# The scores' level of 16 moved from VectorE's masked copies to ScalarE's rectangles, and the first tile's x split behind its last y

## The chip, the core and the metric

The kernel runs on one core of one Trainium2 chip. The metric is device time in microseconds (us) of one execution. Names of the engines: PE is TensorE (matrix products), DVE is VectorE, ACT is ScalarE, POOL is GpSimd, SP is SyncE, which issues most DMAs here. The five run their own programs in order and wait for each other through semaphores.

## The reference

```python
for t in range(S):                       # 768 positions, 4 x 8 heads of 48
    state = f[t][:, None] * state + k[t] (x) v[t]        # f = sigmoid(f_logit)
    y[t] = q[t] @ state
x = y as (3072 tokens, 384)
out = sum over 4 experts of p_e * (relu(x @ w1[e]) @ w2[e])
result = ((out @ m2w1) * (out @ m2w2)) @ w3 @ w_out
```

All of it is float32. A decaying linear attention is followed by a mixture of four experts and a gated block.

## The kernel before, in words

The 3072 tokens are six tiles of 512 (t = 0 to 5). A tile of attention has 4 head pairs, cut into 8 groups of 64 positions. Inside a group the 64 x 64 score matrix is built by levels of size 1, 2, 4, 8, 16 and 32 (LEVELS): at a level of size s, each block of 2s positions has a rectangle in which its first s keys meet its last s queries. `level` on PE computes 64-key products into two PSUM banks (a = 0, 1, for the two heads of a pair), `scale` on DVE multiplies q and k by the decays for the next level, and `select` takes the rectangles out of the banks into the array `scores`. For the levels of 1 to 16 `select` is done by DVE as two masked copies (COPY_PREDICATED, one for each a). For the level of 32, whose rectangle is one of 32 keys at partition 0 and one at partition 64, ACT does it with plain copies (two for each bank).

Behind the levels come, for each half of the heads (two pairs), `turn_k` (PE transposes k, ACT copies it), `update` (PE, ACT copies into `states`), then `state` (DVE: seven or eight steps of faded = state * f, states = states + faded, one after the other, seven in tile 0), `diag_set` (DVE writes the diagonals of the scores) and `y`: PE multiplies q with the states, then the scores with v. `y_out` copies y to the array yT and sends it by small DMAs to x_raw (tiles 0 and 1) or to DRAM. `x_split` makes x into a high part (ACT, CAST x_hi) and a low part (DVE, x_lo), in three pieces kt = 0, 1, 2 of 128 features; the experts' products read both.

Tile 0 is worked in two units, pairs 0 and 1 and pairs 2 and 3 (halves h = 0 and h = 1), side by side; tiles 1 to 5 are one unit each. Beside tile 0 PE has only `w34` (the product w3 @ w_out in 8 columns of blocks, 16 matmul records each, L1173) to fill its time. From then on, the experts' products (`first`, `second`, 9 matmuls for a step, L1076 to L1078) are interleaved with the attention of tiles 1 to 5, and behind these there are the experts and the gated block alone.

One list STEPS, made by generators, orders the work: every engine walks through the same list and takes what is its own. So the place of an entry in the list is its place in the queue of each engine that has a part in it. Of tile 0, `attention` yields after each piece, and adds the x_split of kt = 0 soon behind the y of half 0, and the other two behind the y of half 1. Half 0 lies in features 0 to 191, so that kt = 0 is complete with it.

SP holds the loads of tile 1's f, q and k (`unit_load`, 448 KB for one plane and half) at steps 9 and 12 of the first part, three loads each time. For tiles 2 to 5 one of the six loads comes with each level of the tile before (`plane_load`), behind a wait for that level.

PSUM banks for the attention are taken in turn from 5 (from 3 as soon as the experts run). A bank is free when its reader, DVE or ACT, has counted its semaphore (`bank_free`).

Of the kernel before, what the change touches and what calls it, by code (L numbers as in the profile page):

```python
# [14 lines left out]
HALF = P // 2  # L15
# [18 lines left out]
def build(nc, att_in, v_in, qn_in, kn_in, probs, w1, w2, m2w1, m2w2, w3T, w_out, masks_in, eye_in, ident_in, outT):  # L34
# [21 lines left out]
    NL = len(LEVELS)  # L56
    S_ALL = U_ALL * FT
# [27 lines left out]
    with ExitStack() as ctx:  # L85
# [77 lines left out]
        def unit_parts(t, p0, p1, steps):  # L163
# [6 lines left out]
            for li in range(NL):  # L170
                steps.append(("level", t, p0, p1, li))
                steps.append(("scale", t, p0, p1, li))
                if 0 < t < NT - 1:
                    steps.append(("plane_load", t + 1, li % NHALF, (0, 2, 1)[li // NHALF]))
                if cut_up:
                    yield "level"
                steps.append(("select", t, p0, p1, li))
                if p0 == 0:
                    for c in ({4: (0, 1)} if t == 0 else {3: (0, 1), 5: (2, 3)}).get(li, ()):
                        steps.append(("diag_mult", t, c))  # L180
                    if li == (5 if t == 0 else 4):
                        for c in (0, 1):
                            steps.append(("diag_sum", t, c))
                            steps.append(("diag_load", t, c + 2))
                yield "selected"
# [37 lines left out]
        def attention(steps):  # L223

            later, part = [], 0
            for t in range(NT):
# [3 lines left out]
                while waiting or live:  # L230
# [4 lines left out]
                    for unit in list(live):  # L235
                        while later and later[0][0] <= part:
                            steps.extend(later.pop(0)[1])
                        did = next(unit, "end")
                        if did == "end":
                            live.remove(unit)  # L240
                            continue
                        part += 1
                        if t == 0 and did == "y":
                            later.append((part + 1, [("x_split", t, 0)]))
                        elif t == 0 and did == "tile":
                            later.append((part, [("x_split", t, 1), ("x_split", t, 2)]))
                        yield t, did
# [14 lines left out]
        def first_part(steps, att):  # L262
            weights = first_weights(steps)
            for step in count():
# [8 lines left out]
                if step in (9, 12):  # L273
                    steps.append(("unit_load", 1, step // 12))
# [184 lines left out]
        def selected_value(t, li, a):  # L459
            return 2 * (NL - 1) * t + 2 * li + a + 1  # L460
# [58 lines left out]
        def bank_free(use):  # L519
# [3 lines left out]
            if what == "level":  # L523
                p0, _, li, a = rest
                if li == NL - 1:
                    return corner_copied[lane(p0)], 4 * t + 2 * a + 2
# [76 lines left out]
        def sync_program(eng):  # L603
            w = Waits(eng)

            def plane_load(t, h, plane):
                if t >= 2:
                    for half in range(NHALF):
                        w.wait_ge(y_state_done[half], t - 1)

                    w.wait_ge(level_done[0], level_value(t - 1, 2 * (0, 2, 1).index(plane) + h))
# [23 lines left out]
            for what, *index in STEPS:  # L635
                if what == "unit_load":
                    unit_load(*index)
                elif what == "plane_load":
# [155 lines left out]
        def act_program(eng):  # L794
# [3 lines left out]
            for what, *index in STEPS:  # L798
# [6 lines left out]
                elif what == "select" and index[-1] == NL - 1:  # L805
# [3 lines left out]
                    w.wait_ge(selected[ln], selected_value(t, li - 1, 1))  # L809
                    for a in range(2):  # L810
                        bank = banks[bank_of["level", t, p0, p1, li, a]][:, :].rearrange("p (g i) -> p g i", i=size)
                        for b in range(2):
                            keys, groups = slice(64 * b, 64 * b + size), slice(p0 * NC, p1 * NC)
                            eng.copy(scores[keys, groups, a, size:2 * size], bank[keys, groups, :]).then_inc(corner_copied[ln], 1)
# [86 lines left out]
        def dve_program(eng):  # L901
# [57 lines left out]
            for what, *index in STEPS:  # L959
# [10 lines left out]
                elif what == "select" and index[-1] < NL - 1:  # L970
# [93 lines left out]
        def pe_program(eng):  # L1064
# [65 lines left out]
            def y(t, h):  # L1130
# [21 lines left out]
                w.wait_ge(selected[ln], selected_value(t, NL - 2, 1))  # L1152
                w.wait_ge(corner_copied[ln], 4 * t + 4)
# [150 lines left out]
```

## Time and profile before

| what | value |
|---|---|
| median of 3 runs | 1304.33 us (1302.16 to 1310.38) |
| profiled execution, its own time | 1303.2 us |
| its span in the trace | 1301.1 us |
| PE busy | 1268.4 us of the span, 97% |
| DVE, ACT, POOL busy | 515.2, 336.9, 296.2 us |
| chain that ended last | PE 92%, DVE 4%, issue 2%, ACT 1% |

The span is the trace from its first to its last instruction; 2.1 us of the execution's own time lie around it. The second of the busy figures says how little of the time is not PE's: 32.7 us of the span.

### The profile page before, as it was taken

The numbers are of one execution on the slowest core, as the hardware profiler recorded it, in microseconds if no ns is written. First come the engines' busy times: TensorE is split into PE (matmuls) and PEld (weight loads), VectorE is DVE, ScalarE is ACT, GpSimd is POOL, SyncE is SP. The second block draws the span as 40 slices with busy tenths as digits, with TensorE's granted clock in tenths as the row PEclk, the third lists the DMA queues.
The fourth block names the chain that finished last, engine by engine and source line by source line (L and its number), as shares of the span: only waits on it lengthen the run. The fifth ranks groups of instructions, "written<-read, shape, count | busy, mean of one in ns | idle before, by whom it ended". The sixth has DMA issues, their size and how long they took to land.

```text
span 1301.1 us, 26218 instructions
## 1 busy us (share of the span) xinstructions
PE 1268.4 (97%) x11842; PEld 1030.3 (79%) x11842; DVE 515.2 (40%) x699; ACT 336.9 (26%) x560; POOL 296.2 (23%) x219
## 2 busy tenths in 40 slices
PE   8889999999899899999999999999999999999998
PEld 5557878788787788888888888888888888888887
DVE  5645555664674766322222222222221232222222
ACT  1232433414314313212211221122223222222221
POOL 2214423314424320003111321132314301001000
PEclk9989999999899999999999999999999999999999
DMA  9944535336335312102221322142423010010000
GB/s 292 244 143 140 163 104 163 114 112 194 85 114 175 107 60 82 54 32 102 82 81 57 129 81 81 57 130 82 129 81 121 25 49 25 25 49 25 25 25 25
DMA packets 57519, 125.65 MB, mean 97 GB/s; under 512 B 5760, under 2 KB 30464, under 8 KB 57408
## 3 DMA queue, kind: packets, MB, share of 16 engines
q1 hardware_dynamic: 57280, 123.78, 30.0%
q8 instruction: 93, 1.52, 0.5%
q10 hardware_dynamic: 128, 0.20, 0.1%
q14 instruction: 18, 0.15, 0.0%
HBM read 97.96 MB, written 24.43 MB: 94 GB/s over the span
## 4 chain that ended last, share of the span: by engine, by line
PE 92%; DVE 4%; issue 2%; ACT 1%; SPq 0%; DMA 0%; POOL 0%; DVEq 0%
PE hps L1076 12%; PE acc L1076 12%; PE hps L1078 12%; PE hps L1077 12%; PE acc L1078 12%; PE acc L1077 12%; PE ring L1100 5%; PE acc L1173 3%; PE ring L1078 3%; PE ring L1076 3%; PE ring L1077 3%; DVE faded L954 1%; DVE states L957 1%; PE ring L1147 1%; PE ring L1161 1%
## 5 line engine op out<-in xcount | busy, mean ns | idle before, releaser
L1036 DVE SCALAR_TENSOR_TENSOR h_lo<-hps,h_hi 128x512 fp32r<-128x512 f32 x192 | 132.6, 691 | 424.8 <-ACT h_hi L891 424.8
L1076 PE MATMUL hps<-x_hi,w_half_hi 128*128 128x512 f32 x720 | 284.8, 396 | 1.7 <-DVE h_lo L1036 1.6
L1078 PE MATMUL hps<-x_hi,w_half_lo 128*128 128x512 f32 x720 | 280.9, 390 | 1.3 <-issue 1.3
L1077 PE MATMUL hps<-x_lo,w_half_hi 128*128 128x512 f32 x720 | 280.6, 390 | 0.0
L891 ACT ACTIVATE h_hi<-hps 128x512 fp32r<-128x512 f32 x192 | 114.9, 598 | 588.7 <-PE hps L1078 588.6
L1076 PE MATMUL acc<-h_hi,w_half_hi 128*128 128x512 f32 x576 | 227.6, 395 | 0.0
L1077 PE MATMUL acc<-h_lo,w_half_hi 128*128 128x512 f32 x576 | 224.9, 390 | 0.0
L1078 PE MATMUL acc<-h_hi,w_half_lo 128*128 128x512 f32 x576 | 224.8, 390 | 0.0
L767 POOL TENSOR_TENSOR w_half_lo<-raw,w_half_hi 128x768 fp32r<-128x768 f32 x72 | 133.8, 1863 | 217.7 <-ACT w_half_hi L883 217.7
L1076 PEld LDWEIGHTS hps<-x_hi,w_half_hi 128*128 128x128 f32 x720 | 135.2, 188 | 32.9 <-issue 2.3
L1078 PEld LDWEIGHTS hps<-x_hi,w_half_lo 128*128 128x128 f32 x720 | 135.3, 188 | 28.4
L1077 PEld LDWEIGHTS hps<-x_lo,w_half_hi 128*128 128x128 f32 x720 | 135.4, 188 | 27.1
L786 POOL TENSOR_TENSOR x<-weighted,x 128x512 f32<-128x512 f32 x54 | 72.8, 1377 | 276.6 <-DVE weighted L1062 276.6
L1076 PEld LDWEIGHTS acc<-h_hi,w_half_hi 128*128 128x128 f32 x576 | 108.7, 189 | 22.9
L1078 PEld LDWEIGHTS acc<-h_hi,w_half_lo 128*128 128x128 f32 x576 | 108.6, 188 | 22.9
L1077 PEld LDWEIGHTS acc<-h_lo,w_half_hi 128*128 128x128 f32 x576 | 108.8, 189 | 22.0
L919 DVE TENSOR_TENSOR fqk<-fqk 112x2048 f32<-112x2048 f32 (+1 forms) x35 | 74.2, 2120 | 60.1 <-PE ring L1100 57.2
L1100 PEld LDWEIGHTS ring<-fqk 48*64 48x64 f32 (+1 forms) x4384 | 66.2, 130 | 24.2 <-issue 21.9
L1100 PE MATMUL ring<-fqk 48*64 48x32 f32 (+1 forms) x4384 | 71.4, 216 | 7.9 <-issue 7.2
L791 POOL TENSOR_TENSOR x_lo<-x_raw,x_hi 128x512 fp32r<-128x512 f32 x18 | 23.1, 1288 | 195.6 <-ACT x_hi L856 195.6
L761 POOL TENSOR_TENSOR fqk<-fqk 112x256 f32<-112x256 f32 (+5 forms) x35 | 23.1, 660 | 168.3 <-DVE fqk L919 168.3
L883 ACT CAST w_half_hi<-raw 128x768 fp32r<-128x768 f32 x72 | 59.7, 830 | 2.4 <-issue 2.4
(87 smaller groups left out, 1265.6 us busy)
## 6 DMA issues: line engine op xcount, KB each, us to landing
raw<-w SPq DMA_DIRECT2D x32, 768.0 KB, 4.6
fqk<-att_in SPq DMA_DIRECT2D x36, 448.0 KB, 5.4
x_dram<-x SPq DMA_DIRECT2D x17, 768.0 KB, 3.7
x_raw<-y_dram SPq DMA_DIRECT2D x15, 768.0 KB, 4.4
x<-x_dram SPq DMA_DIRECT2D x11, 768.0 KB, 4.4
p_bc<-probs_dram SPq DMA_DIRECT2D x24, 256.0 KB, 4.7
qn_sb<-qn_in SPq DMA_DIRECT2D x24, 192.0 KB, 4.4
kn_sb<-kn_in SPq DMA_DIRECT2D x24, 192.0 KB, 4.7
```

The source lines that it names most:

```text
L761: eng.tensor_tensor(f[:, :, 1, last], f[:, :, 0, last], f[:, :, 1, last], ALU.mult).then_inc(f_product[ln], 1)
L767: eng.tensor_tensor(lo[:, cols], raw[:, cols], hi[:, cols].bitcast(F32), ALU.subtract).then_inc(w_split, 1)
L786: eng.tensor_tensor(x2[:, m, :], weighted[:, m, :], x2[:, m, :], ALU.add).then_inc(summed, 1)
L883: eng.copy(hi[:, cols], raw[:, cols]).then_inc(w_hi, 1)
L891: eng.activation(h_hi[:, :], hps[s % 2][:, :], ACT.Relu).then_inc(h_hi_done, 1)
L919: eng.tensor_tensor(parts, parts, faded_by, ALU.mult).then_inc(qk_scaled[ln], 1)
L1036: eng.scalar_tensor_tensor(lo[:, :], hps[s % 2][:, :], 0.0, hi[:, :].bitcast(F32), ALU.max, ALU.subtract).then_inc(h_lo_done, 1)
L1076: eng.matmul(bank, l_hi, r_hi, start=start, stop=False)
L1077: eng.matmul(bank, l_hi, r_lo, start=False, stop=False)
L1078: return eng.matmul(bank, l_lo, r_hi, start=False, stop=stop)
L1100: made = eng.matmul(out, K[rows, pair, gi * HALF:gi * HALF + keys], right[rows, block:block + m, :], start=True, stop=True)
L1173: made = eng.matmul(bank, w3_sb[ft % NW][:, k, :], wout_sb[:, k, :], start=k == 0, stop=k == FT - 1)
```

## The change

1. `MASKED = 4`: only the levels of 1, 2, 4 and 8 are selected by DVE. The level of 16 goes to ACT, as the level of 32 has been: for each of the two banks, two partition halves b and two blocks m, a plain copy of 16 keys, so eight copies for a unit. `corner_copied` counts all copies (8 for the level of 16, 4 for the level of 32 in a unit), and `bank_free` and the `y` on PE wait for the new counts. `selected` counts 8 for a tile and no longer 10.
2. All three pieces of tile 0's x_split stand together behind the y of half 1.
3. `unit_load` of tile 1 at steps 9 and 12 is gone. Its six loads come as `plane_load` with the six levels of tile 0's second unit, each with a wait for that level.

```diff
+    MASKED = 4
+    RECTANGLES = [2 * 2 * HALF // (2 * size) for size in LEVELS[MASKED:]]
...
-                if 0 < t < NT - 1:
+                if t < NT - 1 and p1 == PAIRS:
                     steps.append(("plane_load", t + 1, li % NHALF, (0, 2, 1)[li // NHALF]))
...
-                        if t == 0 and did == "y":
-                            later.append((part + 1, [("x_split", t, 0)]))
-                        elif t == 0 and did == "tile":
-                            later.append((part, [("x_split", t, 1), ("x_split", t, 2)]))
+                        if t == 0 and did == "tile":
+                            later.append((part, [("x_split", t, k) for k in range(KT)]))
...
-                if step in (9, 12):
-                    steps.append(("unit_load", 1, step // 12))
...
-                if li == NL - 1:
-                    return corner_copied[lane(p0)], 4 * t + 2 * a + 2
+                if li >= MASKED:
+                    return corner_copied[lane(p0)], copied_value(t, li, a)
...
+                if t:
+
+                    w.wait_ge(level_done[lane_of_half(t - 1, NHALF - 1)], level_value(t - 1, 2 * (0, 2, 1).index(plane) + h))
...
-                elif what == "select" and index[-1] == NL - 1:
+                elif what == "select" and index[-1] >= MASKED:
...
-                        for b in range(2):
-                            keys, groups = slice(64 * b, 64 * b + size), slice(p0 * NC, p1 * NC)
-                            eng.copy(scores[keys, groups, a, size:2 * size], bank[keys, groups, :]).then_inc(corner_copied[ln], 1)
+                        for b, m in itertools.product(range(2), range(blocks)):
+                            at = 2 * size * m
+                            keys = slice(64 * b + at, 64 * b + at + size)
+                            eng.copy(scores[keys, groups, a, at + size:at + 2 * size],
+                                     bank[keys, groups, m, :]).then_inc(corner_copied[ln], 1)
...
-                elif what == "select" and index[-1] < NL - 1:
+                elif what == "select" and index[-1] < MASKED:
```

The instructions of PE and of POOL stand in the same order in both kernels. Three other queues change.

DVE around the end of tile 0, before: state steps of half 1, with the x_lo piece among them (states and faded are the state chain, yT the copy of y out of PSUM, carry the state for the next tile).

```order
58 L954 TENSOR_TENSOR faded<-states,fqk 112x96
59 L957 TENSOR_TENSOR states<-states,faded 112x2x48
60 L1013 TENSOR_TENSOR x_lo<-x_raw,x_hi 128x512
61 L954 TENSOR_TENSOR faded<-states,fqk 112x96
...
69 L989 COPY_PREDICATED scores<-eye,diag 128x1024
70 L966 TENSOR_TENSOR fqk<-fqk 112x1024
71 L1001 COPY yT<-ring 48x8x64 x2
72 L1008 COPY carry<-states 112x192
73 L1013 TENSOR_TENSOR x_lo<-x_raw,x_hi 128x512 x2
74 L915 TENSOR_TENSOR fqk<-fqk 112x2048
```

The same place on DVE in the changed kernel.

```order
63 L959 TENSOR_TENSOR faded<-states,fqk 112x96
64 L962 TENSOR_TENSOR states<-states,faded 112x2x48
65 L994 COPY_PREDICATED scores<-eye,diag 128x1024
66 L971 TENSOR_TENSOR fqk<-fqk 112x1024
67 L1006 COPY yT<-ring 48x8x64 x2
68 L1013 COPY carry<-states 112x192
69 L1018 TENSOR_TENSOR x_lo<-x_raw,x_hi 128x512 x3
70 L920 TENSOR_TENSOR fqk<-fqk 112x2048
```

The x_lo of kt = 0 has moved from between the third and the fourth state step to the other two, so that nothing but state steps stands in the chain.

ACT in the same stretch, before (x<-acc is the copy of a block of w34, fqk the sigmoid of tile 1).

```order
18 L840 COPY yT<-ring 112x8x64
19 L840 COPY yT<-hps 48x8x64 x2
20 L862 COPY x<-acc 128x384
21 L856 CAST x_hi<-x_raw 128x512
22 L804 ACTIVATE fqk<-fqk 112x2048
23 L840 COPY yT<-hps 112x8x64
24 L846 DMA x_raw<-yT 48x512 x2
25 L883 CAST w_half_hi<-raw 128x768 x2
26 L862 COPY x<-acc 128x384
27 L856 CAST x_hi<-x_raw 128x512 x2
```

And ACT in the changed kernel, from the second unit's level of 16 on.

```order
16 L818 COPY scores<-ring 16x8x16 x4
17 L818 COPY scores<-ring 32x8x32 x4
...
23 L867 COPY x<-acc 128x384
24 L806 ACTIVATE fqk<-fqk 112x2048
25 L845 COPY yT<-hps 112x8x64
26 L851 DMA x_raw<-yT 48x512 x2
27 L888 CAST w_half_hi<-raw 128x768 x2
28 L867 COPY x<-acc 128x384
29 L861 CAST x_hi<-x_raw 128x512 x3
```

The sigmoid of tile 1 no longer stands behind a CAST that needs landed y; the three casts of x are together, and copies of 16 keys stand ahead of those of 32.

SP beside tile 0's levels, in the changed kernel (w_sb is a block of w3, w_dram a block of w34 going out, qn_sb and kn_sb what the diagonals need). Before, three loads of fqk stood in row 19 and three just ahead of row 31, and none in between or behind.

```order
18 L624 DMA w_sb<-w3T 128x8x128
19 L617 DMA fqk<-att_in 112x1024 x2
...
26 L617 DMA fqk<-att_in 112x1024
...
31 L713 DMA probs_dram<-probs_norm 128x4x24
32 L617 DMA fqk<-att_in 112x1024
33 L692 DMA w_dram<-x 128x384
34 L624 DMA w_sb<-w3T 128x8x128
35 L617 DMA fqk<-att_in 112x1024
36 L708 DMA raw<-w 128x3x512
37 L617 DMA fqk<-att_in 112x1024
```

The six loads are spread over the queue, and four of them now stand, with their waits, between other loads.

## Rows read from the trace of the kernel before

**Rows 1.** The page's busy time: us, share of the span, instructions.

```profile
PE 1268.4 (97%) x11842; PEld 1030.3 (79%) x11842; DVE 515.2 (40%) x699; ACT 336.9 (26%) x560; POOL 296.2 (23%) x219
```

**Rows 2.** Waits of PE: who for whom, us in total, times, longest.

```profile
PE ring L1147 <- DVE states L957: 13.6, 4, 5.1
PE ring L1100 <- issue: 7.2, 5, 3.2
...
PE hps L1111 <- DVE fqk L919: 1.0, 1, 1.0
```

**Rows 3.** Timeline of PE, 60 to 100 us: start, us, instruction, [idle before].

```profile
67.01 5.43 PE L1173 MATMUL acc<-wout_sb,w_sb 128*128 128x384 f32 x16
77.55 0.34 PE L1147 MATMUL ring<-fqk,states 48*48 48x64 f32 x2 [5.12 <-DVE states L957]
...
81.52 5.43 PE L1173 MATMUL acc<-wout_sb,w_sb 128*128 128x384 f32 x16
...
93.85 0.69 PE L1076 MATMUL hps<-x_hi,w_half_hi 128*128 128x512 f32 x1
```

**Rows 4.** Timeline of DVE, 60 to 95 us.

```profile
64.48 0.26 DVE L957 TENSOR_TENSOR states<-states,faded 112x96 f32<-112x96 f32 x1
74.59 0.69 DVE L1013 TENSOR_TENSOR x_lo<-x_raw,x_hi 128x512 fp32r<-128x512 f32 x1 [9.85 <-ACT x_hi L856]
...
77.42 1.30 DVE L989 COPY_PREDICATED scores<-eye,diag 128x1024 f32<-128x1024 int32 x1
...
87.61 2.68 DVE L1013 TENSOR_TENSOR x_lo<-x_raw,x_hi 128x512 fp32r<-128x512 f32 x2 [4.26 <-ACT x_hi L856]
90.21 2.28 DVE L915 TENSOR_TENSOR fqk<-fqk 112x2048 f32<-112x2048 f32 x1
```

**Rows 5.** Timeline of ACT, 60 to 95 us.

```profile
73.94 0.62 ACT L856 CAST x_hi<-x_raw 128x512 fp32r<-128x512 f32 x1 [4.50 <-DMA x_raw<-yT]
...
86.96 1.14 ACT L856 CAST x_hi<-x_raw 128x512 fp32r<-128x512 f32 x2 [0.38 <-DMA x_raw<-yT]
```

**Rows 6.** Windows: stretch, length, busy time of each engine (instructions), PEclk, DMA share, GB/s.

```profile
64.70:67.00 2.30, 2.12 (x121) 1.93 (x120) 0.04 (x1) 0.00 (x0) 0.00 (x0) 1.00 0.00 0
77.50:81.50 4.00, 3.77 (x120) 3.50 (x120) 2.32 (x2) 0.00 (x0) 1.60 (x1) 0.51 0.01 4
40.30:44.30 4.00, 4.00 (x17) 2.67 (x14) 1.90 (x3) 0.38 (x1) 2.56 (x3) 0.57 1.08 303
```

**Rows 7.** Timeline of DVE in tile 0's second unit, 53 to 58 us.

```profile
53.98 0.42 DVE L938 COPY_PREDICATED scores<-masks,hps 128x256 f32<-128x256 int32 x1
54.31 0.44 DVE L938 COPY_PREDICATED scores<-masks,ring 128x256 f32<-128x256 int32 x1
...
56.27 1.22 DVE L919 TENSOR_TENSOR fqk<-fqk 112x1024 f32<-112x1024 f32 x1
```

**Rows 8.** Groups of ACT with shapes apart: count, busy us, mean ns, idle before.

```profile
L814 ACT COPY scores<-ring 32x512 f32<-32x512 f32 x20 | 11.6, 578 | 5.1 <-PE ring L1100 4.8
...
L814 ACT COPY scores<-ring 32x256 f32<-32x256 f32 x6 | 2.2, 363 | 4.1 <-PE ring L1100 4.0
```

**Rows 9.** Timeline of ACT, then of DVE, around tile 1's level of 16.

```profile
125.14 0.83 ACT L883 CAST w_half_hi<-raw 128x768 fp32r<-128x768 f32 x1
128.74 0.60 ACT L891 ACTIVATE h_hi<-hps 128x512 fp32r<-128x512 f32 x1 [2.77 <-PE hps L1078]
...
132.18 0.68 DVE L1036 SCALAR_TENSOR_TENSOR h_lo<-hps,h_hi 128x512 fp32r<-128x512 f32 x1
```

**Rows 10.** Line L613, all loads of fqk: us from issue to landing.

```profile
DMA to landing us min/median/max: 3.6/5.4/12.2
```

**Rows 11.** Timeline of PE and SP, and the DMA queues in 36.5:39.7 (packets, MB, share).

```profile
39.73 0.66 PE L1100 MATMUL ring<-fqk 48*64 48x32 f32 x29 [3.16 <-issue]
...
26.72 4.97 SPq L613 DMA_DIRECT2D fqk<-att_in  x3
...
q8 instruction: 1, 0.02, 2.6%
```

More of the change, by code:

```diff
@@ L1 @@
 from contextlib import ExitStack
+import itertools
 from itertools import count
@@ L459, in selected_value, with copied_value @@
         def selected_value(t, li, a):
-            return 2 * (NL - 1) * t + 2 * li + a + 1
+            return 2 * MASKED * t + 2 * li + a + 1
+        def copied_value(t, li, a):
+            return sum(RECTANGLES) * t + sum(RECTANGLES[:li - MASKED]) + RECTANGLES[li - MASKED] // 2 * (a + 1)
         def starts_batch(t, gi):
@@ L609, in plane_load @@
                         w.wait_ge(y_state_done[half], t - 1)
-                    w.wait_ge(level_done[0], level_value(t - 1, 2 * (0, 2, 1).index(plane) + h))
+                if t:
+                    w.wait_ge(level_done[lane_of_half(t - 1, NHALF - 1)], level_value(t - 1, 2 * (0, 2, 1).index(plane) + h))
                 loaded = (f_loaded, q_loaded, k_loaded)[plane][h]
@@ L635, in sync_program @@
             for what, *index in STEPS:
-                if what == "unit_load":
-                    unit_load(*index)
-                elif what == "plane_load":
+                if what == "plane_load":
                     plane_load(*index)
@@ L808, in act_program @@
                     w.wait_ge(level_done[ln], level_value(t, li))
-                    w.wait_ge(selected[ln], selected_value(t, li - 1, 1))
+                    w.wait_ge(selected[ln], selected_value(t, MASKED - 1, 1))
+                    blocks, groups = HALF // (2 * size), slice(p0 * NC, p1 * NC)
                     for a in range(2):
-                        bank = banks[bank_of["level", t, p0, p1, li, a]][:, :].rearrange("p (g i) -> p g i", i=size)
-                        for b in range(2):
-                            keys, groups = slice(64 * b, 64 * b + size), slice(p0 * NC, p1 * NC)
-                            eng.copy(scores[keys, groups, a, size:2 * size], bank[keys, groups, :]).then_inc(corner_copied[ln], 1)
+                        bank = banks[bank_of["level", t, p0, p1, li, a]][:, :].rearrange("p (g m i) -> p g m i", m=blocks, i=size)
+                        for b, m in itertools.product(range(2), range(blocks)):
[3 more added lines that the diff above has]
+                                     bank[keys, groups, m, :]).then_inc(corner_copied[ln], 1)
                 elif what == "turn_k":
@@ L1151, in y @@
                 made.then_inc(y_state_done[h], 1)
-                w.wait_ge(selected[ln], selected_value(t, NL - 2, 1))
-                w.wait_ge(corner_copied[ln], 4 * t + 4)
+                w.wait_ge(selected[ln], selected_value(t, MASKED - 1, 1))
+                w.wait_ge(corner_copied[ln], copied_value(t, NL - 1, 1))
                 w.wait_ge(diag_set[ln], t + 1)
```

## The prediction, made before the changed kernel ran

> **What bounds the kernel now.** I read the page's busy time first: PE is busy for 1268.4 us of 1301.1 [rows 1]. So no shortening of DVE's or ACT's work can show in the time except where PE stands still or runs slowly, and the views to read next are the waits of PE and the windows with its granted clock. The waits [rows 2] hold three kinds that the change can reach: PE waits for DVE's state steps four times, 13.6 us in total, the longest 5.1; it stops five times at L1100, and waits there for nothing that the profile shows ("issue"), 7.2 us in total, the longest 3.2; and it waits once, 1.0 us, for a scale on DVE.
>
> The timelines tell where the longest one comes from. At 67.01 PE starts one block of w34 (5.43 us), ends at 72.44, and its next work, tile 0's y of half 1, starts only at 77.55, behind 5.12 us of idleness [rows 3]. DVE had done three of seven state steps of that half by 64.74 (a step is two instructions), and then stood for 9.85 us before x_lo of kt = 0 [rows 4], which waited for ACT's x_hi, which waited for y of half 0 to land by DMA [rows 5]. The last four steps and the diagonals came only behind it: x_lo from 74.59, the diagonals from 77.42 [rows 4]. So a piece of work that PE needs at 93.85 [rows 3] holds up one that PE needs at 72.4. The clock falls with it: in 77.50 to 81.50 the granted clock is 0.51, PE's lower level of 1.2 GHz, and this y takes 3.77 us of PE's time; the y of half 0, with as many products, took 2.12 us at the full 2.4 GHz [rows 6].
>
> **The change, part by part.**
>
> *x_split of kt = 0 behind the last y.* The state chain of half 1 then has no foreign piece. From 64.74 its remaining eight instructions take what they took behind x_lo, from 75.2 to 77.42, so 2.2 us, and end at 67.0; the diagonals add 1.3 and end at 68.3. PE comes for them at 72.4, four microseconds later, so the 5.12 us go completely, and what is late next is nothing on DVE: ACT's sigmoid of tile 1 also loses the CAST ahead of it and its wait of 4.50 us. With the idleness I take the fall of the clock away too, 3.77 less 2.12, so 1.65 us. What it adds: one CAST (0.57) and one x_lo (0.69 to 1.34, from the pair's 2.68 us) behind the landing. Before, the pair of x_lo ended at 90.3, 8.8 us behind the end of y at 81.5, and PE's first product of the experts, which needs kt = 0 alone to begin, came at 93.85, 12.3 behind. With three pieces the last ends about 1 us later, still 2.5 us ahead of the need; cover is two blocks of w34 and tile 1's first level, all on PE. DVE's scale of tile 1 that stands behind x_lo (90.21, [rows 4]) gets about 1 us later, against the end of y, and PE wants its result only after the first step of the experts. Sum of this part: -5.12 - 1.65 = -6.8 us.
>
> *The level of 16 off DVE.* In tile 0's second unit the two masked copies stand at 53.98 and 54.31, and the last ends at about 54.65, where the state steps of half 0 begin; then comes the scale of 56.27 to 57.49 [rows 7], for which PE waits 1.0 us [rows 2]. Without them everything from 54.65 on moves up by 0.65 us, and this wait falls to about 0.35. Gain: 0.65 us. The first unit's pair and those of tiles 1 to 5 have no PE wait behind them: in these tiles DVE then waits for PE's next level or for the experts' h. The states waits of the later tiles (13.6 less 5.1, so 8.5 us in three places [rows 2]) come long after the level of 16, behind work that PE itself releases; I leave them as they are. Gain there: 0.
>
> *The level of 16 on ACT.* The trace has no copy of 16 keys. The nearest rows have as many elements for each partition in tiles 1 to 5 (16 x 16 = 256): 363 ns; tile 0 has 128, and from 578 ns at 512 elements and 363 at 256 [rows 8] a line gives 0.26 us. So eight copies are 2.9 us in tiles 1 to 5 and 2.1 us in a unit of tile 0. Bounds are 0.26 and 0.58 each, 2.1 and 4.6 us for eight. What is queued behind them, in tile 1, the tightest: they begin at 125.2, behind h_hi; behind them stand the weights' CAST (0.5 us until the next may start) and the h_hi that was at 128.74. It would start at 128.6 by 2.9 us, at 130.3 by 4.6; DVE takes its h_lo at 132.18 only, because a scale stands ahead [rows 9]. Both ends are covered. Banks: the level of 32 needs a bank that is free after four copies, at 126.7, and PE comes to it only behind the product that releases the h_hi at 128.74 [rows 9]. POOL's split of weights gets up to 3 us later, with its next work due later still. Cost: 0.
>
> *Tile 1's six loads.* They now wait for levels 1 to 32 of the second unit. The last, a half of q, would go out when the level of 32 is done, a little ahead of the scale at 56.27 [rows 7]; with the slowest landing of any fqk load, 12.2 us [rows 10], it is there by 68.5, and PE's first level of tile 1 comes behind y and a block of w34, at about 79. Behind the waits on SP stand the loads of w3 and of the diagonals, each of which waited longer for its own reason. Cost: 0. There may be a gain. PE stopped for 3.16 us in the middle of a level, at 36.57 to 39.73, while one packet of the instruction queue (q8) passed, at a DMA share of 1; ten microseconds earlier three fqk loads went into SP's queue, which took 4.97 us [rows 11]. Only one goes there now, the second follows some 5 us later and the third at about 40. If code arrives sooner for it, up to the whole 3.16 us go, and with them the clock's fall at 40.30 to 44.30 (0.57 [rows 6], so 0.43 x 4.0 = 1.7 us): ends 0 and 4.8. I take 1.2, near the lower end, because w3 and the first fqk load still fill the engines at 32 to 37 us.
>
> The stop shows PE going on after a packet of code has passed, beside full DMA engines [rows 11]. The Trainium skill has on its page "Runtime: NRT & Kernel Launch", section "Instruction fetch mechanics", that code is refilled in blocks of 16 KiB and that crossing a block costs little, "mostly hidden", and on "DMA: Bandwidth & Descriptors", section "Queues, rings and completion order", that a DMA engine takes its queues in turn, packet by packet. By that a fetch waits for one packet, however many loads are queued, and this gain would be 0. The stop of 3.16 us is against "mostly hidden".
>
> Sum against the profiled execution: 1303.2 - 6.8 - 0.65 - 1.2 = 1294.6. The median of the runs is 1.1 us above that execution, so I forecast 1295.7.
>
> **The rivals.**
>
> *Code comes in time.* The whole 4.8 us instead of 1.2: 1292.1. For it: the stops lie where the loads were issued. Against: the DMA share stays at 1 there. With 0 from this part the time is 1296.9, inside my forecast's own range.
>
> *The clock falls elsewhere.* Three later waits for states stay, 8.5 us in all, and PE's stream comes 8 us earlier than before. A fall like the one at 77.5 costs 1.65 us. Two more, or two longer ones, give back 3.3 to 6.6: 1299 to 1302. For it: the falls do not follow the length of the idle time alone in any row that I have.
>
> *Another wait takes the place.* y of half 1 could still wait, for ACT's copy of its states or for a bank, by half of what it did, and with the fall of the clock: only 3 to 4 us are won, 1300.5. Against: the first state steps, which need that copy, are done by 64.74 [rows 4], and PE comes at 72.4.
>
> *Slower: ACT's copies hold up the experts.* Place: ACT's queue in tiles 1 to 5. If a copy of 16 keys costs t, the h_hi behind eight of them is late for DVE once 8t + 1.1 is over 132.2 - 125.2 = 7.0, so from t = 0.74 us; each of five tiles then loses 8t - 5.9 us, and from t = 0.95 us the kernel is slower than before. At 1.2 us, twice the dearest copy row, it would be 1295.7 + 5 x 3.7 = 1314. Against: 512 elements take 578 ns on 32 partitions [rows 8] and 0.60 us on 128 (h_hi, [rows 9]), so the number of partitions has hardly a price here.
>
> **How the numbers follow.** The forecast, with the fetch's gain between 0 and 2.4, has 0.60 (1294.5 to 1297, and 1.5 us more on either side for the spread of a median of three runs that lay 8 us apart). Code in time 0.16, the clock elsewhere 0.14, another wait 0.06, slower 0.04. The range of 8 in 10 goes from 1291 to 1300: it takes in the first rival and the nearer half of the second. One per cent is 13.0 us, about what a measurement of this kernel can tell from no change. Faster by over that needs 1291.3 or less, the first rival and some more: 0.13. Slower by over that (1317.4): the last rival's far end, 0.03. Within: 0.84.
>
> **What the changed profile would show.** The wait of PE's L1147 (its new number) for DVE's states falls from four times to three, and 13.6 to about 8.5 us; DVE has no idle time before the fourth state step of half 1; the end of y of half 1 stands at about 73 to 74 us instead of 81.5, and the granted clock is 1.00 there; the experts begin at about 85 to 86. ACT has 56 copies of 16 keys, 0.26 and 0.37 us each. The stop of 3.16 us in PE's level is there, shorter or not. I would be wrong if the three later waits for states grow, if the clock has more than five lower stretches, or if PE gets a wait for h_lo in tiles 1 to 5.

## The result

| | median | runs |
|---|---|---|
| before | 1307.88 us (1302.16 to 1310.38) | 6 |
| changed | 1295.74 us (1293.33 to 1298.06) | 6 |

The ratio is 0.9909, 95% interval 0.9888 to 0.9930: the changed kernel is 0.9% faster. The profiled execution of it took 1295.5 us (span 1293.5), 7.7 less than the one of before, where the prediction had 8.6. The three runs that stood ahead of the prediction lay at the low end: the later medians of before are 1305.6 to 1307.9, so that the measured gain is 10 to 12 us.

Each run comes with its granted clock. I take a run's time apart by it: time times granted clock, "at the full clock" below, and the rest, which is half of the stretches at the lower level, "in falls". The clock is listed to 0.001, which is 1.3 us of a run, so only the means are of use. A fall also counts where PE stands idle, so the wait of 5.12 us with y of half 1 behind it, 74.6 to 81.4 us at 0.50, is 3.4 us in each column. The means of the runs:

| | at the full clock | in falls |
|---|---|---|
| before (23 and 17 runs) | 1293.6 and 1294.0 | 12.5 and 13.8 |
| changed (6) | 1286.4 | 9.1 |

The difference is 7 to 8 us in the first column and 3 to 5 in the second. The standard errors are 0.3 to 0.6 us in the first column and 0.3 to 0.7 in the second.

### The profile page after: what moved, and what is told of

Same layout as the page of the kernel before. It is cut to its first block, busy times and chain, and to the rows that moved or that the text cites. A ratio compares the mean times of both kernels' runs of the same rounds, so it can differ in the third digit from the quotient of the medians.

```text
span 1293.5 us, 26260 instructions
## 1 busy us (share of the span) xinstructions
PE 1267.2 (98%) x11842; PEld 1029.0 (80%) x11842; DVE 509.7 (39%) x685; ACT 355.6 (27%) x616; POOL 296.4 (23%) x219
## 4 chain that ended last, share of the span: by engine, by line
PE 92%; DVE 4%; issue 2%; POOL 1%; ACT 0%; SPq 0%; DMA 0%; DVEq 0%; POOLq 0%
PE hps L1081 13%; PE acc L1081 12%; PE hps L1083 12%; PE hps L1082 12%; PE acc L1083 12%; PE acc L1082 12%; PE ring L1105 5%; PE acc L1178 3%; PE ring L1083 3%; PE ring L1081 3%; PE ring L1082 3%; DVE faded L959 1%; DVE states L962 1%; PE ring L1166 1%; PE ring L1152 1%
## 5 line engine op out<-in xcount | busy, mean ns | idle before, releaser
L1105 PEld LDWEIGHTS ring<-fqk 48*64 48x64 f32 (+1 forms) x4384 | 66.3, 130 | 21.6 <-issue 20.0
L1105 PE MATMUL ring<-fqk 48*64 48x32 f32 (+1 forms) x4384 | 71.3, 216 | 5.5 <-issue 4.5
L904 ACT CAST h_hi<-h_f 128x512 fp32r<-128x512 f32 x48 | 29.8, 620 | 107.7 <-DVE h_f L1037 107.7
```

Of the source, the lines that this page charges most:

```text
L904: eng.copy(h_hi[:, :], h_f[:, s % NF, :]).then_inc(h_hi_done, 1)
L1105: made = eng.matmul(out, K[rows, pair, gi * HALF:gi * HALF + keys], right[rows, block:block + m, :], start=True, stop=True)
```

## The profile of the changed kernel

PE's and DVE's lines in these views have moved down by five (L1147, where y takes the states, is L1152; L1100, the levels, is L1105). First the page's busy time and then the waits of PE, the view of [rows 1] and [rows 2]:

```profile
PE 1267.2 (98%) x11842; PEld 1029.0 (80%) x11842; DVE 509.7 (39%) x685; ACT 355.6 (27%) x616; POOL 296.4 (23%) x219
```

```profile
PE ring L1152 <- DVE states L962: 8.5, 3, 4.2
PE ring L1105 <- issue: 4.5, 4, 1.7
PE hps L1166 <- issue: 2.4, 1, 2.4
```

The wait for states fell from four times to three, and from 13.6 to 8.5 us. The wait of 1.0 us for a scale has no row any more. A stop (idle time with no releaser, "issue") of 2.4 us stands at L1166, the second part of y, where before had none. The timeline of PE shows where it is (columns as in [rows 3]):

```profile
31.52 0.19 PE L1105 MATMUL ring<-fqk 48*64 48x32 f32 x1 [1.73 <-issue]
...
39.04 0.66 PE L1105 MATMUL ring<-fqk 48*64 48x32 f32 x29 [1.15 <-issue]
...
61.75 0.26 PE L1152 MATMUL hps<-fqk,states 48*48 48x64 f32 x2
...
66.23 0.26 PE L1166 MATMUL hps<-scores,v_sb 64*48 64x64 f32 x2 [2.37 <-issue]
...
66.70 7.12 PE L1178 MATMUL acc<-wout_sb,w_sb 128*128 128x384 f32 x16
...
73.75 0.26 PE L1152 MATMUL ring<-fqk,states 48*48 48x64 f32 x2
...
76.06 5.43 PE L1178 MATMUL acc<-wout_sb,w_sb 128*128 128x384 f32 x16
...
88.39 0.69 PE L1081 MATMUL hps<-x_hi,w_half_hi 128*128 128x512 f32 x1
```

The 5.12 us of [rows 3] are gone: y of half 1 follows its block of w34 at once, at 73.75. But in y of half 0 PE stands still until 66.23, and the block of w34 behind it takes 7.12 us where it took 5.43. The windows, with the columns of [rows 6], give the clock:

```profile
32.60:36.00 3.40, 3.40 (x68) 1.79 (x68) 2.50 (x4) 0.54 (x2) 0.65 (x1) 0.50 1.11 322
63.80:66.30 2.50, 0.13 (x6) 0.07 (x8) 1.50 (x3) 0.00 (x0) 0.00 (x0) 1.00 0.15 37
66.70:70.10 3.40, 3.40 (x12) 1.88 (x7) 0.00 (x0) 3.20 (x5) 0.00 (x0) 0.50 0.07 18
73.70:76.20 2.50, 2.32 (x122) 2.08 (x122) 0.01 (x1) 0.01 (x1) 0.56 (x1) 1.00 0.73 209
115.60:119.00 3.40, 3.40 (x55) 2.86 (x49) 2.74 (x2) 1.80 (x5) 0.37 (x1) 1.00 0.45 135
333.00:339.80 6.80, 5.42 (x124) 4.80 (x125) 1.08 (x3) 1.41 (x3) 0.00 (x0) 0.50 0.01 2
```

y of half 1 runs at the full clock. A fall of 3.4 us stands behind the new stop, half as long as the one at 74.6 to 81.4 in before. The fall that before had at 40.4 to 43.8, behind its stop of 3.16 us, is not gone either: it stands at 32.6 to 36.0, behind the stop of 1.73 us. Where before ran at 0.50 from 115.6 to 119.0, behind its stop of 1.33 us, the clock is 1.00. Later both kernels have a fall of 6.8 us at y of tile 3 (from 333.0 in the changed one), and the changed one has another of 3.4 us from 428.4. In all the lower level takes 17.0 us up to there and 20.4 in before. DVE's timeline, which answers to [rows 4]:

```profile
60.07 0.26 DVE L959 TENSOR_TENSOR faded<-states,fqk 112x96 f32<-112x96 f32 x1 [2.10 <-ACT states L837]
...
63.88 0.26 DVE L962 TENSOR_TENSOR states<-states,faded 112x96 f32<-112x96 f32 x1
64.05 1.29 DVE L994 COPY_PREDICATED scores<-eye,diag 128x1024 f32<-128x1024 int32 x1
...
81.68 3.61 DVE L1018 TENSOR_TENSOR x_lo<-x_raw,x_hi 128x512 fp32r<-128x512 f32 x3 [3.79 <-ACT x_hi L861]
85.21 2.28 DVE L920 TENSOR_TENSOR fqk<-fqk 112x2048 f32<-112x2048 f32 x1
```

The seven state steps run from 60.07 to 64.14 without a gap, nine microseconds ahead of PE. The three x_lo end at 85.2, three ahead of the experts at 88.39. ACT's copies, its groups with shapes apart, as in [rows 8]:

```profile
L818 ACT COPY scores<-ring 16x256 f32<-16x256 f32 x40 | 14.5, 363 | 7.1 <-PE ring L1105 6.3
...
L818 ACT COPY scores<-ring 16x128 f32<-16x128 f32 x12 | 3.1, 256 | 6.2 <-PE ring L1105 6.0
```

A copy of 16 keys costs what one of 32 keys with as many elements a row did in [rows 8], 363 ns.

## The experiments

The parts by themselves came first; before had a median of 1305.89 us beside them (23 runs).

**The order of x_split alone.** Before, with this edit only:

```diff
-    if t == 0 and did == "y":
-        later.append((part + 1, [("x_split", t, 0)]))
-    elif t == 0 and did == "tile":
-        later.append((part, [("x_split", t, 1), ("x_split", t, 2)]))
+    if t == 0 and did == "tile":
+        later.append((part, [("x_split", t, k) for k in range(KT)]))
```

> The kernel before with one part of the change: all three pieces of tile 0's x_split behind the y of half 1. If x_lo of kt = 0 in DVE's queue was the cause (my theory), PE's wait of 5.12 us for the states of half 1 is gone with the clock's fall behind it, and the time falls by about 6.8 us against the kernel before, more than half of what the whole change brings. If the rival holds, that the loads of tile 1 and the arrival of code bring the gain, this part gives 3 us or less, and the stop of 3.16 us in PE's level stays.

Measured: 1297.83 us, ratio 0.9934 (0.9909 to 0.9959). At the full clock 1289.7 against 1293.6, in falls 8.7 against 12.5. The wait of 5.1 us is gone from the waits of PE:

```profile
PE ring L1098 <- issue: 9.1, 9, 1.7
PE ring L1145 <- DVE states L955: 8.5, 3, 4.2
```

So this part is worth 3.9 and 3.8 us in the two columns, where the wait and its fall stand for 3.4 and 3.4. It brings most of the gain. The first row has nine stops of 9.1 us with no releaser where before has five of 7.2. This profiled execution took 1303.26 us, 5.4 above the median of its kernel, so these rows show which wait is gone and not what was gained.

**The level of 16 alone.** Before, with ACT's eight rectangles and the copies' counts that go with them:

```diff
-    if li == NL - 1:
-        return corner_copied[lane(p0)], 4 * t + 2 * a + 2
+    if li >= MASKED:
+        return corner_copied[lane(p0)], copied_value(t, li, a)
```

> The kernel before with the level of 16 on ScalarE alone. My theory: only the 1.0 us wait of PE for the scale of tile 0's second unit shrinks, by 0.65 us; no wait of PE for h_lo grows in tiles 1 to 5, so the time is 0.5 to 1 us shorter, which timing can hardly tell from none. Rival: the eight copies push h_hi behind, and each of five tiles loses 1 us or more, 5 us in all.

Measured: 1304.17 us (12 runs), ratio 0.9983 (0.9966 to 1.0000). At the full clock it is 1290.4, 3.2 below before, but 14.0 are in falls against 12.5. The waits of PE lack the turn_k row of 1.0 us and keep the rest:

```profile
PE ring L1158 <- DVE states L968: 13.6, 4, 5.1
PE ring L1111 <- issue: 6.7, 6, 2.2
```

So the move to ACT costs nothing that can be measured and may gain a little. 1.0 of the 3.2 us is a wait that is gone; for the rest there is no row. Even this wait differs by execution: in the kernel with the order of x_split alone, where DVE still does the level of 16, it was 0.4 us.

**Tile 1's loads alone.** Before, with the six loads spread over the levels of the second unit:

```diff
-    if 0 < t < NT - 1:
+    if t < NT - 1 and p1 == PAIRS:
         steps.append(("plane_load", t + 1, li % NHALF, (0, 2, 1)[li // NHALF]))
-    if step in (9, 12):
-        steps.append(("unit_load", 1, step // 12))
```

> The kernel before with tile 1's six loads spread over tile 0's levels, and nothing else. Theory A (code comes sooner where fewer loads are queued): the stop of 3.16 us in PE's level falls to about 1.2 and the clock's fall behind it shrinks or moves, 2 to 4 us won. Theory B (the loads only move the late code to where they now land): the stop in the level shrinks, and a new one of about 2 us comes in the y of half 0, where the two q halves land; the sum is 0 within 1.5 us.

Measured: 1308.79 us (12 runs), ratio 1.0014 (0.9991 to 1.0037); at the full clock 1293.7 against 1293.6. The stop in the level, 3.16 us in [rows 11], is shorter, as in the changed kernel:

```profile
38.27 0.66 PE L1098 MATMUL ring<-fqk 48*64 48x32 f32 x29 [0.97 <-issue]
```

and the time is the same or a little longer: 2.0 us of stopping stand at 30.4, where before had 1.33, and 0.84 in y of half 0, where it had none, and the falls come at other places. **The opposite test** is the changed kernel with these loads in two groups of three again:

```diff
-    if t < NT - 1 and p1 == PAIRS:
+    if 0 < t < NT - 1:
...
+    if step in (9, 12):
+        steps.append(("unit_load", 1, step // 12))
```

> The changed kernel with tile 1's loads put back to where they were (two groups of three). If the spread loads make the new stop of 2.37 us in the y of half 0 and the clock's fall behind it (4.1 us), and save 2 us at the level, this kernel is about 2 us faster than the changed one, without a stop in the y of half 0. If the spread loads bring a gain in the sum, it is 1 to 3 us slower than the changed one, with the stop of 3 us in the level back.

Measured: 1295.89 us, ratio 0.9923 (0.9895 to 0.9950), 1286.7 at the full clock. The stop in y of half 0 is 0.3 us, the one in the level 1.31, and the time is that of the changed kernel, which neither of the two expectations had. Order and level add up at the full clock: 1293.6 - 3.9 - 3.2 = 1286.5 against 1286.4 and 1286.7 measured. The loads are worth nothing either way that these runs can tell.

**ACT's copies lengthened.** The slower rival said where these would begin to cost. Each copy of 16 keys got one, then two companions of three quarters of its size into a spare tile (`n` is 1 or 2; before had 1305.60 us beside these, in 23 runs):

```diff
+    for more in range(n if size == 16 else 0):
+        w.wait_ge(spare_copied, 4 * n * (spare_used[0] // (4 * n)))
+        eng.copy(spare[keys, more, groups, :], bank[keys, groups, m, 0:12]).then_inc(spare_copied, 1)
+        spare_used[0] += 1
```

> The changed kernel, with each of ScalarE's 56 copies of 16 keys preceded by one more copy of three quarters of the same rectangle (12 of its 16 queries, 192 elements in tiles 1 to 5) into a spare tile that nobody reads. A line through 256 ns at 128 elements and 363 at 256 gives 0.31 us for each, so the eight copies of a level take 8 x (0.363 + 0.31) = 5.4 us instead of 2.9. Theory A (the prediction's rule: a tile loses 8t - 5.9 us, nothing below 5.9): no wait of PE for h_lo in tiles 1 to 5 beyond what the changed kernel has, time as the changed kernel, 1295.7 +- 2. Rival B: ScalarE has no slack there, and each of five tiles loses a good part of the added 2.5 us: 1303 or more, with PE waits for h_lo or for a bank behind ScalarE.

> The same with two spare copies ahead of each copy of 16 keys: 8 x (0.363 + 2 x 0.31) = 7.9 us for a level of 16 in tiles 1 to 5. Theory A (the rule 8t - 5.9): h_lo comes 2.0 us late in each of five tiles, up to 10 us in all, 1300 to 1306, and PE has a new wait for h_lo (or for a bank that ScalarE frees) in tiles 1 to 5 that the version with one spare copy lacks. Rival B (no slack): about 20 to 25 us over the changed kernel. Rival C (more slack than the rule has, because the h_lo that PE needs is two steps ahead): as the changed kernel, 1295.7 +- 2.

Measured: 1301.41 us, ratio 0.9958 (0.9940 to 0.9977), with one; 1304.41, ratio 0.9984 (0.9966 to 1.0003), with two. 1288.6 and 1292.3 at the full clock. The companions were cheaper than estimated. With two of them, tile 1's eight copies on ACT look so:

```profile
112.72 0.50 ACT L822 CAST spare<-ring 16x192 bf16<-16x192 f32 x2
...
118.84 0.36 ACT L824 COPY scores<-ring 16x256 f32<-16x256 f32 x1
119.23 0.83 ACT L894 CAST w_half_hi<-raw 128x768 fp32r<-128x768 f32 x1
120.08 0.60 ACT L902 ACTIVATE h_hi<-hps 128x512 fp32r<-128x512 f32 x1
```

The eight with their companions take 6.5 us, not 7.9, so that by the rule (8t - 5.9) h_lo comes 0.6 us late. Neither kernel has a new wait for h_lo in the waits of PE; of the second:

```profile
PE ring L1111 <- issue: 9.0, 6, 3.3
...
PE hps L1087 <- DVE h_lo L1047: 1.5, 1, 1.5
```

The rule's threshold was hardly reached and thus is not tested. With one companion the time lies between Theory A's 1295.7 +- 2 and Rival B's 1303; with two it lies in Theory A's range, but without the new wait by which it should have come there. The 2.2 and 5.9 us that were added at the full clock have come by another way, which no theory had. The row that grew is the stops: one in tile 1's level of 32, 1.9 us with one companion and 3.3 with two, where the changed kernel has none. Kernels without companions have it too, though: 1.7 us with the order alone, 1.0 in the one with more pieces below. **Instructions or duration?** To tell, the two companions copied one element each (`spare[keys, more, p0 * NC:p0 * NC + 1, 0:1]`), so that ACT issues the same list in less time.

> As the version with each copy of 16 keys three times, but the two spare copies in each case copy one element of a row (of 16 partitions), so ScalarE has the same instructions and waits and each spare copy costs about 0.16 us by the line through 256 ns at 128 elements and 363 at 256 (149 ns at none); the eight copies of tiles 1 to 5 come to 8 x (0.363 + 0.3) = 5.3 us, as in the version with each copy twice. Every run's time times its granted clock is what it would take without falls of the clock: 1286.4 us for the changed kernel (mean of 6), 1288.6 with each copy twice (12), 1292.3 three times (12). Theory A (the duration counts): as twice, 1287 to 1290 at the full clock, 1298 to 1302 in time. Theory B (the number of ScalarE's instructions counts, by where its code is loaded beside PE's): as three times, 1291 to 1293 at the full clock, 1303 to 1306 in time.

Measured: 1298.58 us, ratio 0.9922 (0.9896 to 0.9947; before had 1307.60 beside it, in 17 runs), 1288.9 at the full clock. That is Theory A's value: the duration counts for 3.4 of the 5.9 us. It leaves 2.5 us over the changed kernel for copies that hardly take time. By what way ACT's copies lengthen the time, and whether it is by PE's stops, stays open.

**Loads out of y's way.** In the changed kernel the two loads of q wait for the first products of y of half 0:

```diff
-    if t < NT - 1 and p1 == PAIRS:
+    if t < NT - 1 and p1 == PAIRS and (t or li < 4):
...
     if p0:
+        for li in (4, 5):
+            steps.append(("plane_load", t + 1, li % NHALF, (0, 2, 1)[li // NHALF]))
...
-    if t:
+    if t == 1 and plane == 1:
+        w.wait_ge(y_state_done[0], 1)
+    elif t:
```

> The changed kernel, with tile 1's two loads of q behind the first products of tile 0's y of half 0 (they wait for these) instead of behind the levels of 16 and 32, so that at 52 to 64 us the DMA engines have 0.9 MB less to move. Theory A (the new stop of 2.37 us in y of half 0 comes from a code packet that stands behind these loads): the stop in y of half 0 goes or falls under 1 us, and the low clock of 66.7 to 70.1 us with it; y of half 1 ends up to 4 us earlier, if PE does not have to wait for q of tile 1 instead. Rival B (the code packet comes late for another reason, w3 or the weights' loads): the stop stays at 2 to 2.5 us. Rival C: the stop goes, and another appears within 20 us behind, where q is now loaded; sum 0. The median of the time within 3 us of the changed kernel in each case.

Measured: 1299.49 us, ratio 0.9948 (0.9928 to 0.9968), 1288.6 at the full clock. y of half 0 has no stop now. The queues' rows show the packet of code (q8) in the changed kernel, in 63.2 to 63.4 us,

```profile
q1 hardware_dynamic: 91, 0.05, 104.5%
q8 instruction: 1, 0.02, 40.2%
```

and in this kernel, in 59.8 to 60.9:

```profile
q1 hardware_dynamic: 174, 0.08, 25.7%
q8 instruction: 1, 0.02, 5.7%
```

y's first part ends on PE within 0.2 us in both (62.85 and 62.65), and in 53.8 to 63.2 us the changed kernel's DMA engines are full and bring no packet of q8 at all. In the kernel without the q loads there it comes 3.4 us earlier and PE doesn't stop. More than what is won is lost again, since SP issues the loads only at 70.1, behind those of landed y, and PE waits for them in tile 1's first level, and the clock falls for 6.8 us from 80.8 on:

```profile
  PE ring L1108: 2.6, 1
```

That is a row of who waits for the fqk loads. So the time is 3.8 us above the changed kernel's, a little more than the 3 that the expectation allowed.

How much of the 3.4 us the loads make, one pair of executions can't tell. Up to tile 2 the kernel with one more piece (the last one below) is the same program as the changed one, with both loads of q in place. Its packet of code passed in 61.6 to 61.8 us, 1.6 us earlier than in the changed kernel, with the DMA engines as full:

```profile
q1 hardware_dynamic: 105, 0.06, 104.7%
q8 instruction: 1, 0.02, 35.2%
```

and its stop in y of half 0 was 0.83 us, with no fall behind it:

```profile
64.24 0.26 PE L1166 MATMUL hps<-scores,v_sb 64*48 64x64 f32 x2 [0.83 <-issue]
```

PE has the same instructions up to tile 2 in these kernels, so that their stops can be set side by side (us, one execution each; a dash is under 0.2):

| loads of tile 1 | kernel | in a level, end at 31 to 33 | in a later one, end at 38 to 41 | in y of half 0 |
|---|---|---|---|---|
| two groups | before | 1.33 | 3.16 | - |
| two groups | order alone | 1.33 | 1.46 | - |
| two groups | level of 16 alone | 1.88 | 1.46 | 0.64 |
| two groups | changed, loads in groups | 2.00 | 1.31 | 0.30 |
| two groups | one more piece, loads in groups | 1.45 | 1.69 | - |
| spread | loads alone | 2.00 | 0.97 | 0.84 |
| spread | changed | 1.73 | 1.15 | 2.37 |
| spread | one companion | 2.43 | - | 1.79 |
| spread | two companions | 1.88 | - | - |
| spread | two thin companions | 1.06 | 2.06 | 0.30 |
| spread | one more piece | 1.61 | 0.36 | 0.83 |
| spread, q late | this one | 1.33 | 0.35 | - |

The 3.16 us of before and the 2.37 of the changed kernel are the longest of their columns. With the loads spread the second column is under 1.3 us in five of six kernels and the third over 0.64 in four of six; with the loads in groups neither is so in any. The sums of the three stops are 2.8 to 4.5 us with the loads in groups and 1.9 to 5.3 with all of them spread. So a late packet of code goes with the stop here, and the loads may move it from the level to y, but its size in one trace is not a size of the change.

**Where PE's code is cut.** The stops show no releaser and follow packets of code, so I moved the code alone. The warming products at the start, 9 of 512 columns, were issued as 18 of 256 and then as 36 of 128:

```diff
-    eng.matmul(acc[0][:, :], x2[:, 0, 0:P], x2[:, 0, :], start=True, stop=True)
+    for cut in range(4):
+        some = slice(cut * TN // 4, (cut + 1) * TN // 4)
+        eng.matmul(acc[0][:, some], x2[:, 0, 0:P], x2[:, 0, some], start=True, stop=True)
```

> The changed kernel with each of the nine warming products (of 512 columns, before and behind the first level) issued as two of 256 columns: the same work, but all later code of PE stands 9 products further on. Theory A (where PE's stream crosses into a new piece of code decides how long it stops, so that programs with the same work differ): stops move to other places in the small products of the levels, and the time at the full clock moves by 1 to 3 us from 1286.4 either way. Theory B (stops depend on traffic alone): the same places within 1 us and the same lengths within 0.5 us; 1285.5 to 1287.5 at the full clock, 1294 to 1298 in time.

> The same with four products of 128 columns for each warming product, so 27 products further on. Theory A: a third pattern of stops, 1 to 3 us away from 1286.4 at the full clock. Theory B: as the changed kernel, 1285.5 to 1287.5 at the full clock, 1294 to 1298 in time.

Measured: 1299.41 us, ratio 0.9920 (0.9901 to 0.9940), 1288.1 at the full clock; and 1306.73, ratio 0.9993 (0.9975 to 1.0010), 1291.8 at the full clock. The first is 1.7 us over the changed kernel at the full clock, as Theory A had it, with standard errors of 0.8 and 0.6 and thus not clear by itself. The second is 5.4 over it, more than the 1 to 3 of Theory A, and far outside Theory B. It does all that the changed kernel does and starts its first level 0.35 us later, yet the whole gain is gone. Its waits and two rows of its PE timeline:

```profile
PE ring L1105 <- issue: 13.5, 8, 4.6
PE ring L1152 <- DVE states L962: 8.5, 3, 4.2
```

```profile
32.33 0.31 PE L1105 MATMUL ring<-fqk 48*64 48x32 f32 x5 [4.03 <-issue]
...
180.73 0.43 PE L1105 MATMUL ring<-fqk 48*64 48x32 f32 x4 [4.62 <-issue]
```

The waits for states are the same to 0.1 us; the stops went from 8.2 us (4.5 and 2.4 above, and 0.8 and 0.5 outside the levels) to 13.5, which is as much as the 5.4 at the full clock. In these rows PE had made all but 5 and all but 4 of a level's products. While it stood from 176.1 to 178.2 the data queue used the DMA engines fully and no packet of code passed. It came in 178.2 to 178.4, and the engines were full behind it too. The queues in 176.1 to 178.2, in 178.2 to 178.4 and in 178.4 to 178.8:

```profile
q1 hardware_dynamic: 174, 0.86, 99.5%
...
q1 hardware_dynamic: 20, 0.07, 85.3%
q8 instruction: 1, 0.02, 31.5%
...
q1 hardware_dynamic: 32, 0.13, 106.5%
```

PE went on 2.5 us behind the start of that packet. That full engines make it late is thus not shown; that PE goes on behind it is. Before and the changed kernel have PE's instructions in the same order, so no shift of PE's code stands between these two.

**The waits that are left.** The three waits for states, in tiles 2, 3 and 4, are what the change does not reach. In tiles 2 to 5 four pieces of the experts' products, and no longer three, now stand on PE behind each of the four parts of the state steps, so that y comes four pieces later:

```diff
-    {"level": 3, "selected": 4, "turn_k": 3, "update": 3, "state": 3, "y": 4, "tile": 4}
+    {"level": 3, "selected": 4, "turn_k": 3, "update": 3, "state": 4, "y": 4, "tile": 4}
```

> The changed kernel, with four pieces of the experts' products behind each state step of tiles 2 to 5 instead of three, so that y comes four pieces (12 products of 0.24 us, 2.9 us) later on PE and VectorE has that much longer for the state steps. Theory A: the three waits for states (2.0, 4.2 and 2.3 us) fall to 0, about 1.3 and 0, and the low clock at y of tiles 3 and 5 goes too (6.8 and 3.4 us at half speed, 5.1 us in all): 1295.7 - 7.2 - 5.1 = 1283 to 1289. Rival B: the waits go but the clock falls as often at other places, 1288 to 1291. Rival C: VectorE's h_lo steps slip in between the state steps, so the states end later as well and half of the waits stays, or x of a later tile comes late: 1293 to 1300.

Measured: **1285.53 us**, ratio 0.9851 (0.9826 to 0.9875). At the full clock 1280.4, 6.0 below the changed kernel, and 6.2 in falls instead of 9.1. The waits of PE have no row for states any more:

```profile
PE ring L1105 <- issue: 9.0, 8, 2.4
PE acc L1246 <- DVE x L909: 1.5, 1, 1.5
```

The clock is 1.00 at y of tile 3, where the changed kernel had 0.50 (window 333.0 to 339.8 above):

```profile
335.00:339.00 4.00, 3.82 (x129) 3.33 (x129) 0.03 (x1) 1.57 (x3) 0.00 (x0) 1.00 0.01 4
```

This is Theory A's 1283 to 1289. The stops in the levels are 9.0 us here against 4.5, so they are not what was won. With tile 1's loads in two groups of three as well, by the same edit as above:

> The version with four pieces behind each state step of tiles 2 to 5 (1285.5 us, 1280.4 at the full clock), with tile 1's loads back in two groups of three. Theory A (the spread loads are worth nothing in time, as for the changed kernel: 1286.4 against 1286.7 at the full clock): 1284 to 1288. Rival B (early loads free the code packets of y of half 0, 0.83 us there): 1282 to 1284. Rival C: the early loads delay the stop in the level again: 1288 to 1290.

Measured: 1285.25 us (4 runs), ratio 0.9824 (0.9801 to 0.9848), 1280.4 at the full clock: Theory A once more. Both beat the changed kernel by 10 us.

## Why the prediction was right, and which of its steps were not

**x_split, -6.8.** The mechanism is as forecast: no foreign piece in the chain, no wait, the full clock in this y. By itself the part gave 8.1 us of median and 7.7 of mean, against 6.8. The cover for the later x_lo held, by three microseconds.

**The scale's wait, -0.65.** It is gone whole, 1.0 us, though this wait was 0.3 to 0.4 us in kernels in which DVE still does the level of 16.

**The copies on ACT, 0.** 363 and 256 ns against an estimate of 0.37 and 0.26, and no wait behind them. The isolated part is 3.2 us faster at the full clock, more than the 0.65; why, beyond the 1.0, wasn't settled. A shift of PE's code is not it, as PE's instructions stand in the same order; ACT's and DVE's do not.

**The code fetch, -1.2.** This is the step that failed. It took the stop of 3.16 us and the fall of 1.7 behind it as a fixed cost of the queued loads, with ends 0 and 4.8. With the loads in the same groups and the same instructions on PE four other kernels stopped there for 1.3 to 1.7 us, so 3.16 was the size of one execution. In the changed kernel's trace the stop did shrink, by 2.0 us to 1.15, and a shorter one ahead of both by 0.3. But the stop at 31 us grew by 0.4 and took the fall with it, so that nothing of the 1.7 was won; 0.5 us came as a wait for DVE's copies, and 2.37 us with a fall of the clock (7.12 less 5.43, so 1.7) in y of half 0. By 76 us this is a loss of 2.7 us and not a gain. So y of half 1 ends at 76.1 us and not at 73 to 74, and the experts begin at 88.4 and not at 85 to 86. What hid it in the sum is luck of the same kind: the stop and the fall at 114 to 119 us of before became 0.8 us without a fall, 2.2 us won, which the forecast didn't have. Taken over all runs the loads' part is 0 (1293.7 against 1293.6).

Of the two values that stood beside each other the one by which a fetch does not depend on the queued loads came nearer in the sum. Its mechanism stays open. The Trainium skill's page "DMA: Bandwidth & Descriptors", section "Queues, rings and completion order", has the engines take their queues in turn, packet by packet; by this two loads more would cost a fetch next to nothing. The two traces that differ in the loads of q are against it by 3.4 us, but two executions with the loads in place differ by 1.6 us themselves, so neither is shown. The Trainium skill's page "Runtime: NRT & Kernel Launch", section "Instruction fetch mechanics", calls the crossing of a block "mostly hidden"; stops of 2.37, 3.16 and 4.62 us, each with a packet of code ahead of its end, are against it here.

**The rivals.** "The clock falls elsewhere" happened twice, at the new stop and from 428.4 us on, and was offset by the fall at 115.6 that is gone. "Code in time" did not happen: stops of 8.2 us are left of 9.3. "Another wait takes its place" did not occur. For "slower" there is no sign at 363 ns a copy. Of the signs of being wrong none came: the three later waits for states are 8.5 us, the clock has four lower stretches, and no wait for h_lo is new.

**The base.** The 1303.2 us of the profiled execution lie 2.4 to 4.7 us below the later medians of before. The forecast time was met by a kernel that gained more than the forecast 8.6, from a base that was higher than assumed. That the medians agree to 0.1 us is luck; the part that is understood is x_split's.

## What to carry to other kernels

Take a piece that waits for a landing out of a chain that PE needs sooner, and look for the same wait in later tiles: there one more piece of cover at each step won 10 us, nearly as much as the whole change. Do not take the length of one stop in one trace for its cost: see it in several executions, or in kernels with the same instructions up to there. Before a difference below about 1% is put down to a change, shift the code by some instructions that do nothing new and see how far the time moves.

## What the runs showed of the hardware

27 more products ahead of the same stream moved the mean time by 11.5 us (1295.5 to 1307.0), 5.4 at the full clock and 6.2 in falls, and 9 more by 3.0. Stops in the streams of small products were 0.5 to 4.6 us long, and PE went on 2.4 to 3.0 us behind the start of a packet of code: at 66.23 us behind one in 63.2 to 63.4, at 64.24 behind one in 61.6 to 61.8, at 180.73 behind one in 178.2 to 178.4. The clock did not do the same behind waits of the same length: behind the wait for states of 2.29 us in tile 4 the clock stayed at 1.00 in before and fell for 3.4 us in the changed kernel.

DVE's state steps take longer while POOL works. In the kernel with one more piece, on DVE and then on POOL:

```profile
323.70 1.88 DVE L962 TENSOR_TENSOR states<-states,faded 112x192 f32<-112x192 f32 x1
...
329.85 0.36 DVE L962 TENSOR_TENSOR states<-states,faded 112x192 f32<-112x192 f32 x1
...
323.42 5.79 POOL L769 TENSOR_TENSOR w_half_lo<-raw,w_half_hi 128x768 fp32r<-128x768 f32 x3
```

The same addition takes 1.88 us beside POOL's subtraction, which ends at 329.2, and 0.36 once that has ended. In the changed kernel two state instructions of 1.88 us each stand beside the same subtraction, ahead of the wait of 4.2 us for the states of tile 3. No run took POOL's work away from there: that it is the cause is read from the times and not tested.
